# Attention with the values as TensorE's weights, and the router on undivided heads

### What does this kernel compute?

```python
scores = np.where(is_sink | in_window, scale * q @ k.T, -1e9)
a = np.exp(scores - max); a = a / (a.sum(-1) + 1e-9)
x = a @ v                          # then (3072, 512): heads side by side
logits = x @ w_gate                # argmax picks the expert, softmax its weight
out[mask] = gate_w * (np.maximum(x[mask] @ w1[e], 0) @ w2[e])
# and once more with a bias by modality
```

### Which lines change?

The values become the weights and the turned probabilities move, 64 columns of weights at a time: the even head of a pair writes the first 64 partitions of `attn_out`, the odd head the last 64, so that the bank holds the output turned. Two pairs are weighed in one odd step. The sinks' share is four matmuls in place of one, from a copy of this batch's sink values. ScalarE copies the bank to `oT`; the gate works on `oT` with weights laid out per head and gives 64 logits, which VectorE multiplies by the inverse sums and adds up over heads. TensorE turns `oT` back to rows, and VectorE's multiplication by the inverse sums reads that. The zero columns between the values, and their clearing, go; the values' load is contiguous.

```diff
-    values = sb("values", [P, NBLK, 2 * H, DH], F32)
+    values = sb("values", [P, NBLK, D], F32)
-    probsT = sb("probsT", [P, 2, 2, 2, P], F32)
+    probsT = sb("probsT", [P, PAIRS, 2, 2, P], F32)
...
         def weigh(j, b):
-            i, k, g = of(j)
+            i, k0, g = of(j)
             pair_out(j, b)
...
+            pair_out(j + 1, b)
+            if k0 == 0 and has(b, 4 * g - 1):
+                pe.wait_ge(oT_ready, b * NBLK + g)
-            for hh in range(2):
-                h = 2 * k + hh
-                for c in range(1 if i == 0 else 0, 2):
-                    mm = pe.matmul(o_ps[:, k * 2 * DH:(k + 1) * 2 * DH], probsT[:, j % 2, hh, c, :],
-                                   values[:, key_block(i, c), 2 * h - hh:2 * h - hh + 2, :].rearrange("p a n -> p (a n)"),
...
+            for k in (k0, k0 + 1):
+                for c in range(first, 2):
+                    for hh in range(2):
+                        h = 2 * k + hh
+                        mm = pe.matmul(o_ps[hh * DH:(hh + 1) * DH, k * P:(k + 1) * P],
+                                       values[:, key_block(i, c), h * DH:(h + 1) * DH], probsT[:, k, hh, c, :],
+                                       start=(k == 0 and c == first), stop=False, skip_group_check=True)
...
+                for k in range(PAIRS):
+                    mm = pe.matmul(o_ps[:, k * P:(k + 1) * P], vsink_now[:, k * P:(k + 1) * P], sinkT[:, :],
+                                   start=False, stop=(k == PAIRS - 1), skip_group_check=True)
...
+        def turn_rows(g, b):
+            pe.wait_ge(oT_ready, b * NBLK + (g + 1))
...
+            for k in range(PAIRS):
+                mm = pe.transpose(bank[:, k * P:(k + 1) * P], oT[:, k, :], ident)
+            mm.then_inc(rows_turned, 1)
...
         def gate(g, b):
-            for c in range(DC):
-                mm = pe.matmul(logits_wide, xT[:, c, :], gate_wide[:, c, :],
+            for k in range(PAIRS):
+                mm = pe.matmul(logits_wide, oT[:, k, :], gate_wide[:, k, :],
...
         def step(s, b):
-            if has(b, s - 2):
-                weigh(s - 2, b)
+            if s % 2 == 1 and has(b, s - 2):
+                weigh(s - 3, b)
...
# ScalarE, after the exponentials of step s
+            if s % 4 == 1 and has(b, s - 2):
+                g = (s - 2) // 4
+                act.wait_ge(out_ready, b * NBLK + (g + 1))
+                nc.scalar.copy(oT[:, :, :].rearrange("p k n -> p (k n)"), o_ps[:, :]).then_inc(oT_ready, 1)
-                nc.scalar.copy(xT[:, :, :].rearrange("p c n -> p (c n)"), t_ps[(5 * (g + 1) + 2) % 2][:, :])\
-                nc.scalar.copy(logits[:, :], logit_ps).then_inc(logits_out, 1)
+                nc.scalar.copy(head_logits[:, :, :].rearrange("p h e -> p (h e)"), logit_ps).then_inc(logits_out, 1)
...
# VectorE
+        def divide_logits(g, b):
+            dve.wait_ge(logits_out, b * NBLK + (g + 1))
+            nc.vector.tensor_tensor(head_parts[:, :, :], head_logits[:, :, :],
+                                    rsum[:, :].unsqueeze(2).broadcast_to([P, H, E]), ALU.mult).then_inc(logit_own, 1)
...
         def choose(g, b):
+            nc.vector.tensor_reduce(logits[:, :], head_parts[:, :, :].rearrange("p h e -> p e h"), AX.X, ALU.add)\
...
-            if s % 4 == 1 and has(b, s - 2):
-                normalise((s - 2) // 4, b)
+            if s % 4 == 3 and has(b, s - 4):
+                normalise((s - 4) // 4, b)
...
# GpSimd, once a batch
+            nc.gpsimd.tensor_copy(vsink_now[:, :], vsink[:, bass.ds(b, 1), :].rearrange("p a n -> p (a n)"))\
```

More of the change, by code:

```diff
@@ L125, in attention @@
     k_lo = sb("k_lo", [P, PAIRS, 2, BAND], F32R)
-    values = sb("values", [P, NBLK, 2 * H, DH], F32)
+    values = sb("values", [P, NBLK, D], F32)
     vsink = sb("vsink", [3 * H * NSINK, B, D], F32R)
+    vsink_now = sb("vsink_now", [3 * H * NSINK, D], F32R)
     probs = sb("probs", [P, 2, H, KEYS], F32)
@@ L133, in attention @@
     nmax = sb("nmax", [P, 2, 2], F32)
-    probsT = sb("probsT", [P, 2, 2, 2, P], F32)
+    probsT = sb("probsT", [P, PAIRS, 2, 2, P], F32)
     sinkT = sb("sinkT", [3 * H * NSINK, P], F32R)
     xrow = sb("xrow", [P, 2, ROW], F32)
-    xT = sb("xT", [P, DC, P], F32)
+    oT = sb("oT", [P, PAIRS, P], F32)
     masks = cst("masks").rearrange("p (a n) -> p a n", a=4)
-    gate_wide = sb("gate_wide", [P, DC, GATE_COLS], F32)
+    gate_wide = sb("gate_wide", [P, PAIRS, GATE_COLS], F32)
+    head_logits = sb("head_logits", [P, H, E], F32)
+    head_parts = sb("head_parts", [P, H, E], F32)
     modal = sb("modal", [P, TILES * 2], I32)
@@ L159, in attention @@
     m_ps = ps("attn_misc", [P, 512], F32)
-    sink_ps, logit_ps, rank_ps, total_ps = (m_ps[0:3 * H * NSINK, 0:P], m_ps[:, 256:264], m_ps[:, 128:136],
+    sink_ps, logit_ps, rank_ps, total_ps = (m_ps[0:3 * H * NSINK, 0:P], m_ps[:, 256:256 + H * E], m_ps[:, 128:136],
                                             m_ps[:, 136:144])
@@ L170, in attention @@
     vsink_zero = sem("vsink_zero")
-    pads_zero = sem("pads_zero")
     setup = sem("setup")
@@ L188, in attention @@
     out_ready = sem("out_ready")
+    vsink_placed = sem("vsink_placed")
+    oT_ready = sem("oT_ready")
+    rows_turned = sem("rows_turned")
     x_ready = sem("x_ready")
-    x_turned = sem("x_turned")
-    xT_ready = sem("xT_ready")
     logits_ready = sem("logits_ready")
@@ L199, in attention @@
     scattered = [sem("scattered_even"), sem("scattered_odd")]
-    dve_own, norm_own, choice_own, place_own = (
-        sem(n) for n in ("setup_own", "norm_own", "choice_own", "place_own"))
+    dve_own, norm_own, logit_own, choice_own, place_own = (
+        sem(n) for n in ("setup_own", "norm_own", "logit_own", "choice_own", "place_own"))
     ident, before, ones = cst("ident"), dram["before_sb"], dram["ones_sb"]
@@ L244, in pair_copy @@
         lo = 1 if i == 0 else 0
-        return copy(probsT[:, j % 2, :, lo:, :], bank[:, :, lo:, :])
+        return copy(probsT[:, k, :, lo:, :], bank[:, :, lo:, :])
     def first_piece(s, b):
@@ L262, in load @@
                 sp.wait_ge(out_ready, b * NBLK + (min(i + 2, NBLK) - NBLK))
-            sp.dma_start(values[:, i, 0::2, :],
-                         dram["v"][bass.ds(b, 1), i].rearrange("a p (h n) -> p (a h) n", h=H))\
+            sp.dma_start(values[:, i, :], dram["v"][bass.ds(b, 1), i].rearrange("a p n -> p (a n)"))\
               .then_inc(values_loaded[i], 16)
@@ L270, in _ @@
           .then_inc(dram["const_loaded"][1], 16)
-        sp.dma_start(gate_wide[:, :, 0:E], dram["w_gate1"].rearrange("p (c e) -> p c e", c=DC)).then_inc(small_loaded, 16)
+        sp.dma_start(gate_wide[:, :, :].rearrange("p k n -> p (k n)"), dram["w_gate1"]).then_inc(small_loaded, 16)
         sp.dma_start(dram["gate_sb"], dram["w_gate2"]).then_inc(small_loaded, 16)
@@ L323, in turn @@
                 if has(b, 4 * g - 1):
-                    pe.wait_ge(xT_ready, b * NBLK + g)
+                    pe.wait_ge(x_ready, b * NBLK + g)
             elif k == 2:
@@ L343, in weigh @@
         def weigh(j, b):
-            i, k, g = of(j)
+            i, k0, g = of(j)
             pair_out(j, b)
-            if k == 0:
+            pair_out(j + 1, b)
+            if k0 == 0:
                 pe.wait_ge(values_loaded[i], (b + g // NBLK) * 16 + 16)
[L348 to L351, removed]
-            for hh in range(2):
-                h = 2 * k + hh
-                for c in range(1 if i == 0 else 0, 2):
-                    mm = pe.matmul(o_ps[:, k * 2 * DH:(k + 1) * 2 * DH], probsT[:, j % 2, hh, c, :],
-                                   values[:, key_block(i, c), 2 * h - hh:2 * h - hh + 2, :].rearrange("p a n -> p (a n)"),
-                                   start=(h == 0 and c == (1 if i == 0 else 0)), stop=False,
-                                   skip_group_check=True)
+            if k0 == 0 and has(b, 4 * g - 1):
+                pe.wait_ge(oT_ready, b * NBLK + g)
@@ new lines, in weigh @@
+            first = 1 if i == 0 else 0
+            for k in (k0, k0 + 1):
[5 more added lines that the diff above has]
+                                       start=(k == 0 and c == first), stop=False, skip_group_check=True)
@@ L359, in weigh @@
             mm.then_inc(pv_done, 1)
-            if k == PAIRS - 1:
-                if isinstance(b, int) and b == 0:
-                    pe.wait_ge(vsink_split, 1)
+            if k0 == 2:
+                if i == 0:
+                    pe.wait_ge(vsink_placed, b + g // NBLK + 1)
                 pe.wait_ge(sink_ready, b * NBLK + (g + 1))
-                bb = b + g // NBLK
-                pe.matmul(o_ps[:, :], sinkT[:, :], vsink[:, bass.ds(bb, 1), :].rearrange("p a n -> p (a n)"),
-                          start=False, stop=True, skip_group_check=True).then_inc(out_ready, 1)
@@ L368, in turn_x @@
-        def turn_x(g, b):
-            pe.wait_ge(x_ready, b * NBLK + (g + 1))
+                for k in range(PAIRS):
```

(73 more changed lines are left out.)

### Where does the old version spend its time?

How to read it: one execution, slowest core, us unless ns; L and a number is a source line. 1 busy time by engine, 2 the same in 40 slices (tenths; PEclk the granted TensorE clock), 3 DMA queues, 4 the chain that set the end, 5 groups by cost and what they waited for, 6 DMA issues and landing times. The chain is left out here.

```text
span 1076.8 us, 23711 instructions
## 1 busy us (share of the span) xinstructions
PE 991.0 (92%) x5772; PEld 820.2 (76%) x5773; DVE 498.6 (46%) x1749; ACT 473.1 (44%) x1140; POOL 236.5 (22%) x313
## 2 busy tenths in 40 slices
PE   6998999997489999999999999949999999999996
PEld 3887878777378888888888888737888888888884
DVE  3767777777636633546363663554111132111132
ACT  4666666666334532535354543505222243222342
POOL 3222222223531111221111131121111221111121
PEclk7999999999689999999999999979999999999998
DMA  5323333335156321235151551027311124111110
GB/s 147 90 91 110 93 106 105 93 112 184 50 209 235 123 101 40 95 133 196 40 185 36 190 189 38 23 91 279 125 48 40 40 99 144 40 49 40 40 40 2
DMA packets 67011, 110.10 MB, mean 102 GB/s; under 512 B 31020, under 2 KB 31900, under 8 KB 66976
## 3 DMA queue, kind: packets, MB, share of 16 engines
q1 hardware_dynamic: 57952, 86.66, 24.9%
q0 software_dynamic: 8880, 22.43, 5.7%
q10 hardware_dynamic: 144, 0.60, 0.2%
HBM read 86.08 MB, written 25.46 MB: 104 GB/s over the span
## 5 line engine op out<-in xcount | busy, mean ns | idle before, releaser
L906 PE MATMUL h_ps<-slots,xhi 128*128 (+1 forms) x440 | 180.8, 411 | 5.2 <-DVE xlo L1058 4.8
L906 PE MATMUL y_ps<-slots,hThi 128*128 x440 | 181.6, 413 | 3.9 <-DVE hTlo L1114 3.9
L908 PE MATMUL y_ps<-slots,hTlo 128*128 x440 | 174.4, 396 | 0.0
L907 PE MATMUL y_ps<-slots,hThi 128*128 x440 | 174.4, 396 | 0.0
L907 PE MATMUL h_ps<-slots,xhi 128*128 (+1 forms) x440 | 173.6, 395 | 0.0
L908 PE MATMUL h_ps<-slots,xlo 128*128 (+1 forms) x440 | 173.4, 394 | 0.0
L1114 DVE TENSOR_TENSOR hTlo<-hT_ps,hThi 128x512 fp32r<-128x512 f32 x110 | 70.9, 686 | 182.1 <-ACT hThi L1037 181.8
L1058 DVE TENSOR_TENSOR xlo<-x_ps,xhi 128x512 fp32r<-128x512 f32 x57 | 39.4, 691 | 239.4 <-ACT xhi L1012 238.5
L1006 ACT ACTIVATE hid<-h_ps 128x512 f32<-128x512 f32 x110 | 65.9, 599 | 191.3 <-PE h_ps L908 191.3
L1032 ACT ACTIVATE yrow<-y_ps,paybuf 128x512 f32<-128x512 f32 x55 | 37.9, 688 | 217.8 <-PE y_ps L908 217.8
L355 PE MATMUL attn_out<-values,probsT 128*128 128x128 f32 x704 | 106.2, 293 | 26.1 <-DVE xrow L572 20.4
(11 more groups left out here) (177 smaller groups left out, 1438.6 us busy)
## 6 DMA issues: line engine op xcount, KB each, us to landing
staging<-in_w SPq DMA_DIRECT2D x48, 1024.0 KB, 6.2
xin<-bucket SPq DMA_DIRECT2D x57, 256.0 KB, 2.7
raw<-in_qk SPq DMA_DIRECT2D x24, 520.0 KB, 3.5
values<-in_v SPq DMA_DIRECT2D x24, 256.0 KB, 4.0
bucket<-zeros POOLq DMA_DIRECT2D x10, 264.0 KB, 2.4
bucket<-zeros SPq DMA_DIRECT2D x6, 264.0 KB, 2.2
paybuf<-bucket POOLq DMA_DIRECT2D x55, 8.0 KB, 2.1
consts<-in_consts ACTq DMA_DIRECT2D x1, 584.0 KB, 6.1
```

What stands on the lines that cost most here:

```text
L906: pe.matmul(out, lhs_hi[:, c, :], hi, start=(start and k == 0), stop=False, skip_group_check=True)
L907: pe.matmul(out, lhs_hi[:, c, :], lo, start=False, stop=False, skip_group_check=True)
L908: mm = pe.matmul(out, lhs_lo[:, c, :], hi, start=False, stop=(stop and k == len(chunks) - 1), skip_group_check=True)
```

### What were the times without the change?

| what | value |
|---|---|
| time, median of 3 runs | 1078.9 us |
| the profiled execution's own time | 1078.93 us |
| its span | 1076.8 us |
| TensorE busy over the span | 991.0 us (92%) |
| VectorE, ScalarE, GpSimd busy | 498.6, 473.1, 236.5 us |
| values x probabilities (L355), 704 matmul instructions | 106.2 us busy, 293 ns each |
| loads of the values (one per block) | 24 transfers of 256 KB |

### What did the forecast say?

TensorE was taken to set attention's pace at 10.16 us a block; with VectorE then limiting at about 8.9, 1.3 us saved over 24 blocks gives 31 us: 1078.9 - 31 = 1047 us, range 1030 to 1070.

### Did it help?

The edit cost 2.0% of the run time.

The changed kernel takes 1101.28 us (median of 4 runs, 1092.85 to 1102.78) against 1078.43 us of the kernel before: a ratio of 1.0199 with a 95% interval of 1.0133 to 1.0265. It is slower, by about 2%, and 1047 us with a range of 1030 to 1070 had been forecast. One of the four runs of the kernel before, a slow one of 1978.38 us, is left out of the ratio. The loss lies in the attention stage. Once a block TensorE runs the rank matmuls, which count for each row how many rows its expert has already; from the first to the last of them the kernel before takes 251.3 us (38.56 to 289.81) and the changed one 274.2 us (38.92 to 313.11); what follows takes 787.0 and 787.9 us of the two spans, 1076.8 and 1101.0 us.

A forecast was written before the change was run, and what follows sets the result against it.

The forecast's parts named there:

- Column halves run side by side: Attention's weigh: even and odd heads' matmuls overlap, so a pair costs about 0.5 us, not 0.96; 1.9 us less a block.
- The wait for `attn_out` goes: TensorE's wait in attention for VectorE to empty the bank before the next weigh disappears, 0.86 us a block.
- The step that failed: Attention block: TensorE falls to about 7.5 us; VectorE limits with 8.3 us of work, about 8.9 with hand-overs between engines.
- TensorE's 7.5 us: TensorE's time per attention block after the change, with the weigh 1.9 us cheaper and the 0.86 us wait gone.
- the 1062 named for that case: Kernel time of about 1062 us if column halves don't overlap and only the attention wait goes.
- VectorE's part: VectorE's work per attention block: 8.3 us, including two more small operations estimated at 0.25 us each.
- The stretch from 151.74 to 161.90 us: Attention stage before the change: taken as one block of 128 rows, 10.16 us, all but 0.86 us matmul work.
- The clock was taken as given: TensorE's clock in the attention stage: read as 1.00 before the change, with no fall priced in.
- The way to slower: Attention: no overlap, two pairs' weigh delays the next turn 0.96 us, starving ScalarE and VectorE; 1091 us; slower 0.06.

### Why was the prediction wrong?

Main cause: a block is as long as a loop of hand-overs between engines, not as any engine's work, and the TensorE time that the change saves lies beside that loop. TensorE then waits more (2.30 us a block in place of 0.91), and its clock falls from 2.4 to 1.2 GHz in part of the blocks; the kernel took 1101.3 us in place of 1078.4. With TensorE's waits filled by idle matmuls the clock stayed at 1.00 and the kernel took 1086.5 us in place of 1101.3: the clock is about 15 us of the 23 lost. With VectorE's copy of the second pair's probabilities moved ahead of `q_lo` (the low part of the next block's queries, which waits for ScalarE), and nothing else, it took 1079.0 us, as before the change: one late hand-over in the loop was enough for the whole loss, by its length and by the clock falls that came with it.

- **Column halves run side by side: right.** It was argued from the row halves of the scores that the weigh of a pair (the product of its probabilities and values) falls from 0.96 to 0.5 us. Two pairs take 1.03 us in 16 instructions, 64 ns each, against 120 ns (0.96 us in 8) before; a single instruction still shows 273 ns (275 before), so twice as many are under way at once. The Trainium skill, page "TensorEngine Tiling (Array Packing)", section "Tiling Modes", says that different tiles can load weights and multiply in parallel; the trace agrees for the multiplying, with these 64 ns.
- **The wait for `attn_out` goes: right, but it gained little.** TensorE's 0.78 us wait for VectorE's multiplication is gone. The next instruction in order, the turn (transpose) of the second pair's probabilities, needs the exponentials, and waits 1.16 us for them where the weigh of the first pair used to lie.
- **The step that failed:** "That would leave TensorE at about 7.5 us, and VectorE becomes the limit", with 8.3 us of work and a block of about 8.9. It added up work by engine and gave the hand-overs between engines 0.6 us. At full clock TensorE is busy 8.94, VectorE 8.52, ScalarE 7.23 us, and the block takes 11.24 us, 2.7 us more than VectorE's work, with every engine waiting for another one in turn. The loop runs from the second pair's exponentials over VectorE's copy of its turned probabilities (held up by `q_lo`, and that by ScalarE's copy of `attn_out`), the weigh, the third turn, the gate, the next block's scores, their maximum and VectorE's choice of the expert to the second pair's exponentials of the next block. The weigh of one pair in the loop (0.96 us) became that of two (1.03 us), so the halved cost gained nothing there; it also waits 0.76 us for the copy. The 1.19 us of TensorE work that a block saves are spent waiting.
- **TensorE's 7.5 us were too low as well.** A full block's 10.13 us fell to 8.94. The sum put the sinks at nothing: their four matmuls take 0.50 us to the next start where one took 0.33 (60.75 to 61.25, and 59.87 to 60.20 before). A smaller slip: with the wait of 0.86 us alone gone, 24 blocks give 20.6 us and 1058 us, not the 1062 named for that case. VectorE's part was near: 8.3 us forecast, 8.52 measured, the two new operations 0.22 to 0.23 us each.
- **The block was read too short.** The stretch from 151.74 to 161.90 us (10.16 us) mixes the short first block of a batch with a full one. Measured from one block's rank matmul (it counts the rows of each expert) to the next one's, a full block takes 11.03 us, the short one 8.76.
- **The clock was taken as given.** It was 1.00 before in every block but the last two, with TensorE busy 10.13 of 11.04 us in a full one. The waits that the change opened brought it down in 10 of 21 blocks, at 1.4 us each for a full block; filled with idle matmuls they brought it down in none of the 21.
- **The other side was named, its price too low.** The way to slower was that the weigh of two pairs holds the next turn back and starves ScalarE, at 1091 us and only if the halves do not overlap. They overlap, and it happened all the same: with VectorE's choice moved behind the next maximum (1086.2 us), the turn behind the weigh of two pairs kept the exponentials waiting until 1.90 us after their maximum began, and with that turn also moved ahead of the weigh this became 1.02 us and the kernel took 1070.2 us.
- **TensorE was not the only limit before, either.** With VectorE's choice moved out of the loop in the kernel before, it gained 0.6% (1073.4 us); a block fell by 0.33 us to 10.70, of which TensorE was busy 10.24. The Trainium skill, page "Perfetto Trace Analysis", section "Identifying the Most-Contended Engine", says to optimize the most-contended engine first, and to judge TensorE's headroom by its weight loads or its share of peak arithmetic rather than by matmul busy time. Here TensorE led by its weight loads, too (8.91 of 11.04 us, VectorE busy 8.25), and 1.19 us less work there, with the order of work that came with it, made the block 0.2 us longer: the rank of an engine did not tell what the saving was worth.

With three shifts of order (copy ahead of `q_lo`, choice behind the next maximum, turn ahead of the weigh of the last two pairs) the changed kernel takes 1065.9 us, 0.9856 of the kernel before (0.9825 to 0.9888), so the saved work is worth something once the order lets it through: some 0.8% against the kernel before with its own choice moved (0.9939). Why a block stays at 10.34 us then, with TensorE busy 9.25, was not settled further than that it waits for exponentials.

### What carries over to other kernels?

Before pricing a saving on the busiest engine, follow one period of the steady state from one instruction to its successor in the next period, and write down which hand-overs lie on that loop: only what is saved on the loop counts, and a second path of nearly the same length hides even that. When work that filled a wait is moved to another step, ask what the engine will do in the old place, and whether its in-order neighbours (a copy behind a split behind a cast) can now arrive in time. Count TensorE's clock as part of the price when a change opens gaps on it.

### What was not expected of the hardware?

The clock fell although no gap was long: between 60 and 240 us TensorE's longest wait in the changed kernel is 1.2 us. Windows of 1 us around one fall, in the columns of the first windows above:

```profile
157.00:158.00 1.00, 0.94 (x11) 0.55 (x9) 0.81 (x5) 0.50 (x2) 0.00 (x0) 1.00 0.99 380
158.00:159.00 1.00, 0.26 (x2) 0.21 (x2) 0.62 (x4) 1.00 (x5) 0.00 (x0) 1.00 0.60 228
159.00:160.00 1.00, 0.97 (x8) 0.61 (x8) 0.21 (x1) 1.00 (x4) 0.00 (x0) 0.88 0.00 0
160.00:161.00 1.00, 0.71 (x6) 0.52 (x6) 0.97 (x5) 0.99 (x6) 0.83 (x1) 0.50 0.00 0
```

The clock goes to half shortly before 160 us, just after TensorE was busy 0.26 us of one; it is back at 1.00 in the window from 167 us. Blocks with the same waits kept 1.00, so the trace does not tell which wait starts a fall. Matmuls of zeros whose results nobody reads, put into these waits, kept the clock up and saved about 15 us.
